# A fused attention and expert kernel: who asks for the first weights, and when SyncE reads a half's flag

### What is the reference?

```python
# q, k, v, f_logit: (4, 8, 768, 48)
f = 1 / (1 + exp(-f_logit))
for t in range(768):
    state = f[:, :, t, :, None] * state + einsum('bhd,bhe->bhde', k[:, :, t], v[:, :, t])
    y[:, :, t] = einsum('bhd,bhde->bhe', q[:, :, t], state)
x = y.transpose(0, 2, 1, 3).reshape(3072, 384)

p = probs / (probs.sum(-1) + 1e-9)                 # (3072, 4)
for e in range(4):                                  # w1 (4, 384, 1024), w2 (4, 1024, 384)
    out += p[:, e:e+1] * (relu(x @ w1[e]) @ w2[e])

logits = out @ phi                                  # second mixture: 32 slots, 8 experts
slots = softmax(logits, axis=0).T @ out
slot_out = relu(slots @ v1[e]) @ v2[e]              # four slots for each expert
result = softmax(logits, axis=1) @ slot_out
```

### Which lines change?

The two loads of the first expert's raw weights leave SyncE's list, where they stood behind unit 1's rows. ACT issues them, in a new step R0 right behind the transposes of unit 1. SyncE, after the rows of a half's last unit (which is odd), reads the half's flag first and issues the next quad's loads behind it; before, the loads came first. In the opening, C2 moves ahead of Y2 (so that the log sums of quad 2 come before unit 2's outputs), W0 stands between Y2 and D2, Y3 follows D2, W1 follows Y3, and W2 stands ahead of X0 rather than behind it.

```diff
 OPENING = (
-    "G0 L0 G1 C0 D0 L1 T0 T1 S0 S1 C1 D1 Y0 Y1 T2 T3 G2 L2 S2 S3 Y2 Y3 C2 D2 "
-    "W0 W1 T4 G3 S4 L3 X0 W2 Y4 C3"
+    "G0 L0 G1 C0 D0 L1 T0 T1 R0 S0 S1 C1 D1 Y0 Y1 T2 T3 G2 L2 S2 S3 C2 Y2 W0 D2 Y3 "
+    "W1 T4 G3 S4 L3 W2 X0 Y4 C3"
 )
@@ SyncE
             def load_beside(u):
-                if u == 1:
-                    sp.dma_start(raw1_0[:], w1_dram[0]).then_inc(raw_in, 16)
-                    sp.dma_start(raw2_0[:], w2_dram[0]).then_inc(raw_in, 16)
                 if u == 5:
@@ SyncE
             for u in range(UNITS):
                 rows_out(u)
                 load_beside(u)
+                if u % PER_HALF == PER_HALF - 1:
+                    redo(u // PER_HALF)
                 if u % 2:
                     next_loads(u)
-                if u % PER_HALF == PER_HALF - 1:
-                    redo(u // PER_HALF)
@@ ACT
             for kind, i, f in STEPS:
-                if kind == "G":
+                if kind == "R":
+                    act.dma_start(raw1_0[:], w1_dram[0]).then_inc(raw_in, 16)
+                    act.dma_start(raw2_0[:], w2_dram[0]).then_inc(raw_in, 16)
+                elif kind == "G":
                     gate_exp(i)
```

### Where does the old version spend its time?

One profiled execution on the slowest core, in us unless ns is written; L12 is line 12 of the kernel. 1 busy time (PEld: TensorE's weight loads), 2 busy tenths in 40 slices (PEclk: granted clock), 3 DMA queues, 4 the chain that ended last, 5 costly groups with the idle time before them and its releaser, 6 DMA issues.

```text
span 1074.0 us, 17708 instructions
## 1 busy us (share of the span) xinstructions
PE 1028.3 (96%) x6997; PEld 965.2 (90%) x6997; DVE 357.4 (33%) x773; ACT 279.5 (26%) x577; POOL 88.1 (8%) x109
## 2 busy tenths in 40 slices
PE   6699999999999999999999999999999999999895
PEld 5588889888899999999999999999999999999543
DVE  5445455554553222222222222222222222222323
ACT  3343233332331331111114111111322222222322
POOL 1340000010000230000005000000220000000000
PEclk9799999999999999999999999999999999999897
DMA  7632442224320330000000300000030004020684
GB/s 145 189 60 59 81 79 62 56 59 83 77 51 13 124 118 1 0 0 0 0 1 1 117 0 0 0 0 0 0 118 1 1 1 176 0 79 1 244 324 176
DMA packets 129761, 67.04 MB, mean 62 GB/s; under 512 B 106656, under 2 KB 125088, under 8 KB 129696
## 3 DMA queue, kind: packets, MB, share of 16 engines
q1 hardware_dynamic: 129696, 66.18, 22.2%
HBM read 56.72 MB, written 4.72 MB: 57 GB/s over the span
## 4 chain that ended last, share of the span: by engine, by line
PE 92%; SPq 3%; DVE 2%; issue 1%; ACT 1%; DMA 0%; DVEq 0%; ACTq 0%
PE ph L1258 13%; PE ph L1260 12%; PE ph L1259 12%; PE po L1277 12%; PE po L1276 12%; PE po L1275 12%; PE pair L1210 2%; PE pc L1234 2%; PE pair L1178 1%; PE pc L1239 1%; PE ph L1407 1%; PE po L1422 1%; PE pc L1218 1%; PE pair L1190 1%; SPq L532 1%
## 5 line engine op out<-in xcount | busy, mean ns | idle before, releaser
L985 DVE SCALAR_TENSOR_TENSOR h_lo<-ph,h_hi 128x384 fp32r<-128x384 f32 x256 | 142.7, 557 | 505.3 <-ACT h_hi L752 504.6
L752 ACT ACTIVATE h_hi<-ph 128x384 fp32r<-128x384 f32 x256 | 126.0, 492 | 567.1 <-PE ph L1260 567.1
L1258 PE MATMUL ph<-xT,w_hi 128*128 128x384 f32 (+1 forms) x768 | 267.5, 348 | 2.2 <-DVE xT L966 2.2
L1275 PE MATMUL po<-w_hi,h_hi 128*128 128x384 f32 x768 | 259.3, 338 | 0.0
L1260 PE MATMUL ph<-xT,w_lo 128*128 128x384 f32 (+1 forms) x768 | 258.4, 336 | 0.0
L1259 PE MATMUL ph<-xT,w_hi 128*128 128x384 f32 (+1 forms) x768 | 258.0, 336 | 0.0
L1277 PE MATMUL po<-w_hi,h_lo 128*128 128x384 f32 x768 | 257.1, 335 | 0.0
L1276 PE MATMUL po<-w_lo,h_hi 128*128 128x384 f32 x768 | 256.7, 334 | 0.0
L1258 PEld LDWEIGHTS ph<-xT,w_hi 128*128 128x128 f32 x768 | 145.1, 189 | 8.8 <-issue 4.7
L1259 PEld LDWEIGHTS ph<-xT,w_hi 128*128 128x128 f32 x768 | 145.1, 189 | 0.0
L1260 PEld LDWEIGHTS ph<-xT,w_lo 128*128 128x128 f32 x768 | 144.9, 189 | 0.0
(11 more groups left out here) (169 smaller groups left out, 701.9 us busy)
## 6 DMA issues: line engine op xcount, KB each, us to landing
v<-in_moe_w_dram SPq DMA_DIRECT2D x15, 1536.0 KB, 10.8
raw<-in_moe_w_dram SPq DMA_DIRECT2D x8, 1536.0 KB, 8.7
f_in<-in_f_logit_dram SPq DMA_DIRECT2D x48, 96.0 KB, 2.5
k_in<-in_k_dram SPq DMA_DIRECT2D x48, 96.0 KB, 2.6
q_in<-in_q_dram SPq DMA_DIRECT2D x48, 96.0 KB, 2.6
v_in<-in_v_dram SPq DMA_DIRECT2D x48, 96.0 KB, 2.6
out_dram<-out_sb SPq DMA_DIRECT2D x5, 768.0 KB, 5.5
x_raw<-yT SPq DMA_DIRECT2D x48, 72.0 KB, 2.2
```

Source lines behind the costliest of these rows:

```text
L752: a.activation(h_hi[:, f % 2, :], ph[f % 2][:, 0:BLK], ACT.Relu).then_inc(h_hi_done, 1)
L985: d.scalar_tensor_tensor(out=h_lo[:, f % 2, :], in0=ph[f % 2][:, 0:BLK], scalar=0.0, in1=h_hi[:, f % 2, :].bitcast(F32), op0=ALU.max, op1= ...
L1258: t.matmul(bank, wh, xh, start=(kk == 0), stop=False, skip_group_check=True)
L1275: t.matmul(bank, hh, w2_hi[:, f, :], start=(f == 0), stop=False, skip_group_check=True)
```

### What were the times without the change?

| what | value |
|---|---|
| median of three runs | 1071.17 us |
| the profiled execution's own time | 1075.71 us |
| its span in the trace | 1074.0 us |
| TensorE matmul busy | 1028.3 us, 96% |
| TensorE weight load busy | 965.2 us, 90% |
| VectorE (DVE) busy | 357.4 us, 33% |
| ScalarE (ACT) busy | 279.5 us, 26% |
| GpSimd (POOL) busy | 88.1 us, 8% |
| share of the chain that ended last: PE / SyncE queue / DVE / ACT | 92% / 3% / 2% / 1% |
| one raw weight load | 1536 KB, 8.7 us from issue to landing |
| one gate load | 96 KB, 2.5 us from issue to landing |

### Did it help?

Run time stayed within half a per cent, down by 0.4%.

The kernel with the change took 1066.97 us (median of six runs, 1066.20 to 1068.18), beside 1071.66 us for the kernel before in six runs (1069.11 to 1072.64). The ratio is 0.996, with a 95% interval of 0.9947 to 0.9973: faster by 4.7 us. The profiled execution after took 1067.22 us, with a span of 1065.5 us.

The account below looks back on a forecast made before the run. TensorE bounds the kernel past about 60 us, SyncE's instruction order the opening. The next limit some 7 us earlier, less 1.5 for weight traffic and new opening, gave 5.5 us earlier: 1065.5 us, range 1061 to 1070.

Parts of the forecast that it names:

- the flag comes about 8.0 us earlier: In the opening, SyncE reads the half's flag before the twelve quad loads: about 8.0 us earlier (45.90 - 37.91).
- The gain stays to the end: After the opening, past about 60 us, TensorE is nearly always busy, so the 5.5 us gained are kept.
- Not all of it comes back: Of 12.8 us in the opening, unit 4's scores and masks and ACT's list leave the next limit some 7 us earlier.
- Without the stall the rows go out up to 4.8 us earlier still.: In SyncE's list, without the third gate load's hold from 28.57 us, rows leave up to 4.8 us earlier.
- They slow the gate, key and row transfers beside them.: In the opening, weights asked for near 15 us slow neighbouring transfers; 1 to 2 us charged together with the new opening.
- The new opening was counted as a cost: In the opening, gate sums and weight splits stand ahead of outputs; 1 to 2 us charged together with the weights' traffic.
- The quad loads that now come 2 us later have slack.: In SyncE's list, quad loads moved behind the flag come 2 us later, claimed to have slack.
- The other side: Weights crowd out the second quad's gates and keys, opening 2 to 4 us longer, 1074 us; chance of slower 0.06.

### Why was the prediction right?

The forecast was 1065.5 us with a range of 1061 to 1070; 1066.97 us was measured. The time moved down by 4.7 us where about 5.7 had been forecast.

**The main cause: the flag.** The copy of x that the dense products need waited for a flag that SyncE read only after twelve loads of the next quad. With SyncE's order alone changed the kernel took 1067.89 us beside 1071.62, 3.7 of the 4.7 us. The copy of x moved from 47.6 to 41.2 us. No kernel with the loads ahead of the flag was faster than before: with only the weights moved to ACT it took 1072.83 us, with only the new opening 1073.36, with both 1072.42. The prediction's step "the flag comes about 8.0 us earlier" measured 45.90 - 38.00 = 7.9 us for the whole change.

**The gain stays to the end.** The prediction said that TensorE is full from there on. Unit 5's score products start 5.4 us earlier in the trace after, and from them to the last unit's the two traces take 288.9 and 288.2 us.

**Not all of it comes back.** Of the 12.8 us by which flag and rows might move, the prediction let 7 count, because unit 4's scores and ACT's own list also stand ahead of x; it took off 1.5 us for the weights' traffic and had 5.5 in sum. In the traces x came 6.5 us earlier, the first dense product 5.25 and unit 5's scores 5.37. Unit 4 was indeed the next limit. With the flag first alone x was ready in time, and the chain that ended last ran from ACT's wait for the weights, over at 36.88 us, through unit 4's scores (39.16) and quad 3's log sums (45.57) to unit 5's transposes (48.70). Moving the first two weight splits behind unit 4's scores as well, with the weights left on SyncE, gave 1066.27 us beside 1071.24, as good as the whole change.

The sum came out within a microsecond, with some luck: the gain expected from the weights' move never came, and the 7 us that the sum let count are less than the flag's own 8. Four steps beside the main one:

- *"Without the stall the rows go out up to 4.8 us earlier still."* This failed. The 3 MB of weights held SyncE's issues whichever engine asked for them. Asked for by ACT at 14 us, they made five of SyncE's issues take 11.2 us where 2.6 would do, 8.7 us too many, against 4.3 too many in the one long issue before. Moreover ACT had unit 3's outputs ready only at 35.85 us in place of 31.62. The last rows of unit 3 were issued by 37.9 us in both traces, so that all of the flag's 7.9 us are SyncE's new order. The move of the weights alone brought nothing (1072.83 against 1071.62 us). What shortened the hold was to ask for half of the weights at first: added to the flag first, the gate loads behind them took 2.5 us in place of 6.2. That kernel took 1066.89 us beside 1071.24, which isn't separated from the flag first alone.
- *"They slow the gate, key and row transfers beside them."* This held. ACT waited 3.1 us for quad 2's gates. With the weights on ACT, the flag first and the old opening, a gate load was 12.1 us on its way where the median is 2.5, and ACT waited 3.6 us for unit 0's rows. That kernel took 1070.01 us, 2.1 more than with the flag alone.
- *The new opening was counted as a cost.* With the weights late it is one: added to the flag first it took 1071.76 us, as ACT then stands 6.6 us for the weights ahead of unit 3's outputs. With the weights early it repays what they cost, from 1070.01 to 1066.97 us: quad 2's log sums go ahead of unit 2's outputs, and so start on TensorE at 29.3 us in place of 35.2. Early weights and new opening together bring 0.9 us beyond the flag (1066.97 against 1067.89, intervals that overlap), and neither does so without the other.
- *"The quad loads that now come 2 us later have slack."* This was wrong for quad 3: VectorE waited 2.4 us for its queries, which landed at 47.1 us. It seems to have cost little. With quad 3's keys and queries asked for first, the kernel took 1066.53 against 1066.97 us, not separated. In that kernel's trace TensorE's and ACT's work for unit 4 and quad 3's log sums is the limit in their place, but at the lower clock, with unit 5's scores at 50.17 us in place of 48.88. What the queries cost at equal clock is not shown.

**The other side** did not come about for the whole change. The prediction had given 1074 us for the case that the weights crowd out quad 2's gates and keys and ACT stands 8 us or more in a wait with outputs behind it. Parts of it are real: the weights on ACT alone cost 1.2 us, and the new opening alone, with a wait of 6.5 us for the weights, 1.7.

**What stays open.** TensorE's granted clock between 38 and 46 us was 1.00 in the profiled execution after and 0.50 in that with the flag alone. How much of the 0.9 us between those two kernels is that, and how often each kernel meets which clock, was not tried: there is one trace for each. Nor does a trace's opening decide its time to the microsecond. From unit 5's scores to the end of the span the profiled executions took 1016.6 us with the whole change, 1014.8 with the flag alone and 1014.9 with the keys and queries first; the three spans are 1065.5, 1065.6 and 1065.1 us.

### What carries over to other kernels?

When an engine that issues DMAs also signs off a result, look at what stands ahead of the sign-off in its list: twelve small issues, 8.0 us in all, stood in a wait on the critical path, and moving them behind it was most of the gain. Moving a large load to another engine's queue didn't take its traffic out of the way; asking first for the half that is needed first shortened the hold, though its gain in time was too small to separate here. A wait that ends earlier is worth only the distance to the next limit: x came 6.3 us earlier with the flag alone, and the kernel gained 3.7. A reordering should be judged together with what it was made for: three edits worth -3.7, +1.2 and +1.7 us alone were worth -4.7 together, not -0.8.

### What did the runs show of the hardware?

SyncE's issues slow down for weights that ACT asked for: an issue is 0.51 us undisturbed, and five took 1.56 to 2.85 us each in the trace after, while the 3 MB were in flight. With the same weights asked for by SyncE itself, one issue took 4.82 us. What it is in the queues that is full no run here shows.

The start is not the same in every execution. Five kernels whose instructions up to unit 1's outputs are identical (those in which ACT asks for the weights behind T1) copied unit 0's outputs at 19.90, 20.97, 21.18, 23.48 and 23.49 us in their profiled executions. The twelve products of unit 1's scores (the second group of score products) started at 15.38, 16.45, 16.66, 16.99 and 17.01 us, and at this stage twelve such products take 1.65 us at one clock and 0.94 at the other; unit 0's twelve took 0.94, 1.65, 1.42, 1.65 and 1.65 us. The Trainium skill, "TensorE: Matmul & The Clock Gate", section "What's actually happening", says that the number of slow matmuls at the start varies from run to run for the same kernel; the traces agree. A gap of this size, 3.6 us, is as large as most effects studied here, so single traces of an opening show mechanisms, and only medians show prices.
